# First two heads of a hashed attention: whole bit sums in one PSUM bank, and another order for the first scores, transposes and marks

**Trace summary.** How to read it: one execution, slowest core, us unless ns; L and a number is a source line. 1 busy time by engine, 2 the same in 40 slices (tenths; PEclk the granted TensorE clock), 3 DMA queues, 4 the chain that set the end, 5 groups by cost and what they waited for, 6 DMA issues and landing times.

```text
span 623.2 us, 10326 instructions
## 1 busy us (share of the span) xinstructions
PE 614.6 (99%) x3370; PEld 537.3 (86%) x3370; DVE 449.1 (72%) x846; ACT 392.5 (63%) x732; POOL 205.8 (33%) x186
## 2 busy tenths in 40 slices
PE   8899999999999999999999999999999999999997
PEld 5899999999999988888888888888888888888886
DVE  6799999998989968976565555676666676746562
ACT  6788979898988856664454444565555355545452
POOL 7449788898877710000000000000000032323330
PEclk9999999999999999999999999999999999999999
DMA  6676878877787222320000000011110023231321
GB/s 189 179 181 152 211 191 213 195 183 181 173 212 168 58 77 73 102 85 18 0 1 0 1 0 2 17 52 52 51 52 17 1 67 95 63 97 51 82 70 52
DMA packets 48596, 57.07 MB, mean 92 GB/s; under 512 B 29920, under 2 KB 33072, under 8 KB 48560
## 3 DMA queue, kind: packets, MB, share of 16 engines
q1 hardware_dynamic: 48272, 56.56, 35.1%
q10 hardware_dynamic: 288, 0.06, 0.1%
HBM read 25.29 MB, written 3.19 MB: 46 GB/s over the span
## 4 chain that ended last, share of the span: by engine, by line
PE 97%; DVE 1%; issue 1%; ACT 0%; SPq 0%; DMA 0%; POOL 0%; POOLq 0%
PE pv_out L948 11%; PE out L1362 11%; PE h L390 10%; PE probs_t L925 10%; PE acc L1169 7%; PE acc L1171 7%; PE acc L1170 7%; PE h L371 7%; PE h L373 7%; PE h L372 7%; PE scores L909 5%; PE scores L910 5%; PE probs_t L958 1%; PE probs_t L884 1%; PE probs_t L885 1%
## 5 line engine op out<-in xcount | busy, mean ns | idle before, releaser
L818 DVE TENSOR_TENSOR pt_lo<-probs_t,pt_hi 128x512 fp32r<-128x512 f32 x144 | 94.3, 682 | 21.8 <-ACT pt_hi L710 21.4
L1214 POOL TENSOR_TENSOR st<-st 128x1 f32<-128x1 f32 x12 | 10.0, 832 | 284.4 <-DVE st L1309 284.4
L1046 ACT ACTIVATE u_sb<-h 128x512 f32<-128x512 f32 x48 | 28.7, 598 | 112.4 <-PE h L373 112.4
L710 ACT ACTIVATE pt_hi<-probs_t 128x512 fp32r<-128x512 f32 x144 | 80.1, 593 | 27.2 <-PE probs_t L925 27.2
L812 DVE TENSOR_SCALAR_CACHE_REDUCE held<-scores 128x768 f32<-128x768 f32 x96 | 90.9, 948 | 3.8 <-PE scores L910 3.8
L694 ACT ACTIVATE probs<-held,nmax 128x768 f32<-128x768 f32 x96 | 89.9, 936 | 4.2 <-DVE held L812 4.0
L948 PE MATMUL pv_out<-pt_hi,v_hl 128*128 128x256 f32 x288 | 75.3, 296 | 0.0
L948 PE MATMUL pv_out<-pt_lo,v_hl 128*128 128x256 f32 x288 | 71.5, 282 | 0.0
L925 PE MATMUL probs_t<-id_sb,probs 128*128 128x128 f32 x576 | 70.7, 272 | 0.1
L1124 DVE TENSOR_SCALAR u_sb<-u_sb 128x512 f32<-128x512 f32 x48 | 20.5, 426 | 66.5 <-ACT u_sb L1046 66.4
L909 PE MATMUL scores<-k_hl,q_hh 128*128 128x384 f32 x192 | 65.0, 338 | 3.1 <-DMA k_hm<-marks 2.1
(11 more groups left out here) (135 smaller groups left out, 1499.3 us busy)
## 6 DMA issues: line engine op xcount, KB each, us to landing
w_raw<-in_w SPq DMA_DIRECT2D x16, 512.0 KB, 4.2
q_hh<-qk_hi SPq DMA_DIRECT2D x31, 192.0 KB, 4.7
qk_raw<-in_qk_t SPq DMA_DIRECT2D x15, 384.0 KB, 5.1
w_raw<-in_w SPq DMA_DIRECT2D x16, 256.0 KB, 2.6
v_raw<-in_v SPq DMA_DIRECT2D x16, 192.0 KB, 3.7
k_hm<-qk_hi SPq DMA_DIRECT2D x16, 192.0 KB, 5.4
moved<-pv_sb SPq DMA_DIRECT2D x16, 192.0 KB, 4.2
inv_all<-inv_rows SPq DMA_DIRECT2D x16, 192.0 KB, 4.5
```

Source lines behind the costliest of these rows:

```text
L818: nc.vector.tensor_tensor(blocks(pt_lo, jj, g), bankful(g), blocks(pt_hi, jj, g), ALU.subtract).then_inc(s_pl[g], 1)
```

**Old kernel.**

- time, median of 3 runs: 625.8 us (625.34 to 627.69)
- the profiled execution's own time: 625.04 us
- its span: 623.2 us
- TensorE busy (PE): 614.6 us, 99%
- VectorE busy (DVE): 449.1 us, 72%
- ScalarE busy (ACT): 392.5 us, 63%
- GpSimd busy (POOL): 205.8 us, 33%
- granted TensorE clock, mean: 0.999

**Reference program.**

```python
q_bits = (np.einsum('bhsd,dk->bhsk', q, proj) > 0)      # 6 bits for each query
k_bits = (np.einsum('bhsd,dk->bhsk', k, proj) > 0)      # 6 bits for each key
mask = q_bucket[:, :, :, None] == k_bucket[:, :, None, :]   # buckets: the bits as a number
scores = np.where(mask, scale * np.matmul(q, k.transpose(0, 1, 3, 2)), -1e9)
attn = softmax(scores)
x = np.matmul(attn, v)                 # 16 heads (2 x 8) of 768 rows by 64
x = x.transpose(0, 2, 1, 3).reshape(1536, 512)
h = x @ w_in;  x = (h * tanh(softplus(h))) @ w_out          # 512 -> 2048 -> 512
h = x @ w_in2; x = layer_norm(h * softmax(h)) * g @ w_out2  # 512 -> 1024 -> 512
```

**Patch.** It touches the first two heads only, and the constants.

- Bit sums: one group of six matmuls into the bank of the attention output, with zero-padded projections, so that the second half of the sequence lands 64 rows below the first and all passes add up in the bank. The bits are then one comparison with zero; the copy of the negated lower sums goes away. The comparison is one for both halves.
- Head 0: VectorE instead of ScalarE prepares the projection. The upper score passes of the first two tiles stand ahead of the wait for the marks. The parts of q are put in place in two halves, so that the first three tiles need only the first half. One key mark block moves from GpSimd to ScalarE. The upper part of k is copied by GpSimd instead of a DMA. The first load of v is issued later.
- Warm-up matmuls: 11 and 7 instead of 15 and 16.
- Head 1: its bit sums stand between the transposes of the first and of the second tile; its bits and marks are made before the remaining lower parts of the first pair; its query marks are written in place by VectorE, and only the key marks go by DMA (2 instead of 4).

The diff, cut to its core:

```diff
+            p_low = sb(att, "p_low", [P, DH + P], F32R)
+            p_up = sb(att, "p_up", [P, DH + 2 * P], F32R)
+            p_up_halves = p_up[:, DH:].rearrange("p (a n) -> p a n", a=2)
+            minus_lo = bits[DH:DH + BITROWS]
...
+            po_bank = att.enter_context(nc.psum_tensor("pv_out", [P, 512], F32))
+            po = po_bank[:, 0:2 * P]
...
+            first_bits = po_bank[:, 0:HALF]
...
+                    second = isinstance(i, int) and i == 1
                     for half in range(2):
                         cols = slice(HALF * half, HALF * half + HALF)
-                        for to, row in ((q_lm, MARKS * half), (k_hm, 32 + MARKS * half)):
+                        for to, row in ((k_hm, 32 + DH * half),) if second else ((q_lm, MARKS * half),
+                                                                                  (k_hm, 32 + MARKS * half)):
                             sp.dma_start(to[DH:DH + MARKS, s, cols].bitcast(F32),
                                          marks[row:row + MARKS].bitcast(F32)).then_inc(s_md, 16)
...
-                load_v(0, 0)
                 load_qk(1, 1)
                 sp.dma_start(id_sb[:], ident).then_inc(c_id, 16)
-                sp.wait_ge(s_hi, 1)
-                sp.dma_start(q_hh[DH:P, 0].bitcast(F32), qk_hi[0:DH, 0].bitcast(F32)).then_inc(s_dh0, 16)
-                sp.dma_start(k_hm[0:DH, 0].bitcast(F32), qk_hi[DH:P, 0].bitcast(F32)).then_inc(s_dh0, 16)
+                for half, ready in enumerate((s_hi0, s_hi)):
+                    cols = slice(HALF * half, HALF * half + HALF)
+                    sp.wait_ge(ready, 1)
+                    sp.dma_start(q_hh[DH:P, 0, cols].bitcast(F32),
+                                 qk_hi[0:DH, 0, cols].bitcast(F32)).then_inc(s_dh0[half], 16)
+                load_v(0, 0)
...
+            def mark_rows(row, half):
+                rows = slice(row + DH * half, row + DH * half + MARKS)
+                return bits[rows], factor[2][rows], factor[3][rows]
+            def marks_at(tile, s, half):
+                return tile[DH:DH + MARKS, s, HALF * half:HALF * half + HALF]
...
+                pool.wait_ge(s_hi0, 1)
+                pool.wait_ge(s_hi, 1)
+                nc.gpsimd.tensor_copy(k_hm[0:DH, 0], qk_hi[DH:P, 0]).then_inc(s_first, 1)
                 pool.wait_ge(s_lo0, 1)
-                pool.wait_ge(s_lo, 1)
-                nc.gpsimd.tensor_copy(q_lm[0:DH, 0], qk_lo[0:DH, 0]).then_inc(s_first, 1)
-                pool.wait_ge(s_first, 1)
+                nc.gpsimd.tensor_copy(q_lm[0:DH, 0, 0:HALF], qk_lo[0:DH, 0, 0:HALF]).then_inc(s_first, 1)
+                pool.wait_ge(s_first, 2)
+                pool.wait_ge(s_bit, 1)
                 pool.wait_ge(c_first, 16)
-                first_marks(pool, nc.gpsimd, k_hm, 32)
+                from_, f, addend = mark_rows(32, 0)
+                nc.gpsimd.tensor_scalar(marks_at(k_hm, 0, 0), from_, f, addend, ALU.mult, ALU.add).then_inc(s_first, 1)
                 pool.wait_ge(s_first, 3)
                 pool.wait_ge(c_sign, 4)
                 split_qk(1, 1, 0)
-                pool.wait_ge(s_first_a, 3)
-                pool.wait_ge(s_dh0, 2 * LOAD)
                 split_v(0, 0, 0)
...
-                act.wait_ge(c_proj, 16)
                 act.wait_ge(c_sign, 4)
-                act.wait_ge(c_zero, 4)
-                for to in (p_both, p_up):
-                    nc.scalar.activation(to[:, :, 0:BITROWS], proj_raw[:], ACT.Copy, scale=factor[1]).then_inc(c_phi, 1)
+                halves_of = [slice(0, HALF), slice(HALF, SEQ)]
                 for half, ready in enumerate((s_hi0, s_hi)):
-                    cols = slice(HALF * half, HALF * half + HALF)
                     act.wait_ge(ld_first[half], LOAD)
-                    nc.scalar.activation(qk_hi[:, 0, cols], qk_raw[:, 0, cols], ACT.Copy,
+                    nc.scalar.activation(qk_hi[:, 0, halves_of[half]], qk_raw[:, 0, halves_of[half]], ACT.Copy,
                                          scale=factor[0]).then_inc(ready, 1)
                 act.wait_ge(s_hi0, 1)
+                nc.scalar.activation(q_hh[0:DH, 0, 0:HALF], qk_hi[0:DH, 0, 0:HALF], ACT.Copy).then_inc(s_first_a, 1)
                 act.wait_ge(s_hi, 1)
-                nc.scalar.activation(q_hh[0:DH, 0], qk_hi[0:DH, 0], ACT.Copy).then_inc(s_first_a, 1)
-                act.wait_ge(s_bits0, 1)
-                nc.scalar.activation(minus_lo[:], bit_bank(0, 0)[DH:DH + BITROWS], ACT.Copy,
-                                     scale=-1.0).then_inc(s_neg0, 1)
-                act.wait_ge(s_bits, 1)
-                nc.scalar.activation(minus_lo_2, bit_bank(0, 1)[DH:DH + BITROWS], ACT.Copy,
-                                     scale=-1.0).then_inc(s_neg, 1)
                 nc.scalar.activation(k_hl[0:DH, 0], qk_hi[DH:P, 0], ACT.Copy).then_inc(s_first_a, 1)
                 act.wait_ge(s_lo0, 1)
                 act.wait_ge(s_lo, 1)
                 nc.scalar.activation(k_hl[DH:P, 0], qk_lo[DH:P, 0], ACT.Copy).then_inc(s_first_a, 1)
+                act.wait_ge(s_bit, 1)
+                act.wait_ge(c_first, 16)
+                act.wait_ge(c_rows_k, 1)
+                from_, f, addend = mark_rows(32, 1)
+                nc.scalar.activation(marks_at(k_hm, 0, 1), from_, ACT.Identity, bias=addend,
+                                     scale=f).then_inc(s_first_a, 1)
+                nc.scalar.activation(q_hh[0:DH, 0, HALF:SEQ], qk_hi[0:DH, 0, HALF:SEQ], ACT.Copy).then_inc(s_first_a, 1)
+                nc.scalar.activation(q_lm[0:DH, 0, HALF:SEQ], qk_lo[0:DH, 0, HALF:SEQ], ACT.Copy).then_inc(s_first_a, 1)
                 exp(0, 0)
                 exp(0, 1)
...
+                dve.wait_ge(c_proj, 16)
+                nc.vector.tensor_scalar(p_up_halves[:, :, 0:BITROWS], proj_raw[:], factor[1], None,
+                                        ALU.mult).then_inc(c_phi, 1)
                 dve.wait_ge(c_phi, 1)
-                nc.vector.scalar_tensor_tensor(out=p_both[:, :, DH:DH + BITROWS], in0=proj_raw[:], scalar=factor[1],
-                                               in1=p_both[:, :, 0:BITROWS], op0=ALU.mult,
+                nc.vector.scalar_tensor_tensor(out=p_low[:, DH:DH + BITROWS], in0=proj_raw[:, 0], scalar=factor[1],
+                                               in1=p_up_halves[:, 0, 0:BITROWS], op0=ALU.mult,
                                                op1=ALU.subtract).then_inc(c_plo, 1)
...
+                def first_bit(i):
+                    dve.wait_ge(s_bits, i + 1)
+                    if i == 1:
                         dve.wait_ge(s_mk0, 2)
                         dve.wait_ge(s_first, 3)
-                    upto(s_mk, dve, i - 1)
-                    nc.vector.tensor_tensor(bits[0:BITROWS], bit_bank(1, 0)[0:BITROWS], minus_lo[:],
+                        dve.wait_ge(s_first_a, 4)
+                    nc.vector.tensor_scalar(bits[0:FIRST_ROWS], first_bits[0:FIRST_ROWS], 0.0, None,
                                             ALU.is_gt).then_inc(s_bit, 1)
+                def query_marks(i, half):
+                    dve.wait_ge(s_bit, i + 1)
+                    from_, f, addend = mark_rows(0, half)
+                    nc.vector.tensor_scalar(marks_at(q_lm, i, half), from_, f, addend, ALU.mult,
+                                            ALU.add).then_inc(s_mk1 if i else s_mk0, 1)
...
-                for half, (neg, to, from_, done) in enumerate(((s_neg0, bits[0:BITROWS], minus_lo[:], s_bit0),
-                                                               (s_neg, bits_2, minus_lo_2, s_bit))):
-                    dve.wait_ge(neg, 1)
-                    nc.vector.tensor_tensor(to, bit_bank(0, half)[0:BITROWS], from_, ALU.is_gt).then_inc(done, 1)
                 dve.wait_ge(c_rows, 1)
                 dve.wait_ge(c_first, 16)
-                first_marks(dve, nc.vector, q_lm, 0)
+                first_bit(0)
+                for half in range(2):
+                    query_marks(0, half)
+                nc.vector.scalar_tensor_tensor(out=p_both[:, :, DH:DH + BITROWS], in0=proj_raw[:], scalar=factor[1],
+                                               in1=p_up_halves[:, :, 0:BITROWS], op0=ALU.mult,
+                                               op1=ALU.subtract).then_inc(c_both, 1)
+                nc.vector.tensor_copy(p_both[:, :, 0:BITROWS], p_up_halves[:, :, 0:BITROWS]).then_inc(c_both, 1)
                 row_max(0, 0)
                 row_max(1, 1)
                 row_max(2, 0)
...
+                            start = first and p == 0
+                            if start:
+                                row_max(n + 3, jj + 3)
                             probs_lo(t, jj, 0)
-                            row_max(n + 3, jj + 3)
+                            if start:
+                                first_bit(1)
+                                mark(1)
+                            else:
+                                row_max(n + 3, jj + 3)
                             if p == 2:
```

(157 more changed lines are left out.)

34 lines of the change are left out of this document (14 added, 20 removed).

**Estimate beforehand.** TensorE was taken to bound the kernel from head 1's first scores on; 5 us earlier there, against added matmuls, VectorE work and up to 0.5 us of trailing, gave 4.4 us off: 621.4 us, range 619.8 to 623.6 us.

**After the run.** Change in run time: -0.36%.

The changed kernel takes 623.83 us (median; 623.22 to 625.87) against 626.59 us for the kernel before (625.34 to 628.51), timed side by side. The ratio is 0.9964, with a 95% interval of 0.9953 to 0.9975: faster, by 2.3 to 2.8 us, where 4.4 us were forecast. A run's mean granted TensorE clock reads either 0.999 to 1.000 or 0.996 to 0.997, and the median is 1.6 to 2.3 us longer with the lower reading, which 2 of the 14 runs of the changed kernel have and 17 of the 35 runs of the kernel before whose clock is on record. At the higher reading the changed kernel takes 623.75 us and the kernel before 625.53 us (10 runs) or 625.33 us (8 runs of another series), so that like compared with like gives 1.6 to 1.8 us. Why the kernel before has the lower reading more often is not shown.

What follows compares the result with a forecast made beforehand.

Steps and rivals of the forecast that it cites:

- TensorE sets the end: Steady stretch, 30 to 40 us: TensorE busy 10.00 of 10.00 us, VectorE 8.62; only an earlier start of head 1's scores counts.
- these come 5 us earlier: Head 1's first scores, at 23.41 us before, were to start 5 us earlier in all.
- 2 us from head 0: Head 0's start: one copy fewer, earlier projection, marks over three engines, upper passes first; first maximum 2 us earlier.
- 2 us from earlier marks of head 1: Head 1's marks: made about two VectorE operations earlier, some 2 us.
- 1 us from two DMAs fewer: From head 1's marks to its scores, 4.7 us with four DMAs: two fewer save about 1 us.
- VectorE then trails by up to 0.5 us: VectorE's queue of maxima and lower parts, 86% busy in the steady stretch, falls behind by up to 0.5 us.
- its rival: VectorE or GpSimd holds head 1 at the old 23.4 us; time 626.5 us; within 0.5% had chance 0.17.
- the additions: Costs set against the 5 us: two more bit-sum matmuls a head, about 1 us further VectorE work at the start.
- the layers behind simply shift: Layers after the attention: they move earlier with the 4.4 us expected off the end.

**Why the gain was real, and about half of the forecast.**

The forecast said: TensorE sets the end; it waits only before head 1's first scores; these come 5 us earlier (2 us from head 0, 2 us from earlier marks of head 1, 1 us from two DMAs fewer), VectorE then trails by up to 0.5 us, and 4.4 us come off the end, to 621.4 us (range 619.8 to 623.6). The terms add up to 4.5; the last 0.1 us has no term of its own. Measured were 623.83 us and a ratio of 0.9964 (0.9953 to 0.9975), a gain of 2.3 to 2.8 us, or 1.6 to 1.8 us between runs with the same mean granted clock, and the time just outside the range.

In the profiled executions head 1's first scores came 2.23 us earlier and not 5. The three terms measured +1.30 us (head 0), +2.24 us (from the first maximum to the marks, 5.75 instead of 7.99 us) and -1.30 us (from the end of the marks to the scores, 6.01 instead of 4.71 us).

**Right: where the time comes from, the direction, and the earlier marks.** TensorE's wait of 2.11 us for head 1's mark DMA is gone, and from 20 to 25 us it is busy for 5.00 us where it was busy for 2.89. The marks, made two VectorE operations earlier, gave 2.24 us where 2 had been expected.

**Main cause of the shortfall, and the step that failed: writing head 1's query marks in place was to save 1 us and lost 1.3 us, because VectorE became what head 1 waits for.** The forecast let VectorE trail by up to 0.5 us, from its load of 86% in the steady stretch. That was the wrong stretch. From 15 to 20 us VectorE had been busy for 4.89 of 5 us already before the change, and from 8 to 15 us it now is for 6.07 of 7 us (4.72 before); TensorE waits 1.89 us for it at 19.7 us. The forecast had named this as its rival, with all of the gain gone; it came true in part, with the scores at 21.18 us and not at the old 23.4 us. The work that the change adds is the joint projection (which only head 2's bit sums need), 1.07 us, ahead of the first maximum, and the two query mark blocks of head 1 in place, 1.54 us together, at 17.3 us.

The runs show it. With these query marks sent by DMA again, and nothing else changed, TensorE's transposes of the third pair of tiles, from which it runs without a gap for some 50 us, came 12.44 us behind the first maximum instead of 13.63 us, and the kernel took 622.28 us instead of 623.83 (623.75 at the same mean granted clock). The intervals of these two ratios overlap (0.9925 to 0.9964 and 0.9953 to 0.9975). With one weight load issued later in both kernels they do not: 0.9914 (0.9897 to 0.9930) with the query marks by DMA and 0.9952 (0.9935 to 0.9969) without, 620.69 against 622.40 us at the same clock. With the blocks only moved back in VectorE's queue, the 1.89 us wait fell to 0.20 but 0.94 us of waiting came up one step later; the transposes stayed at 13.63 us and the time at 624.12 us. So it is the amount of VectorE's work, and this change of order did not help. About 0.57 us of the 1.54 us was VectorE standing still beside GpSimd, as the last section shows.

**Why two DMAs fewer saved nothing.** All that lay between the end of the marks and the scores had been read as the price of four DMAs. Once the marks are made early (15.2 instead of 18.7 us), the DMAs run beside TensorE's other work: with all four in place TensorE waited 0.25 us for the last one, which is all that fewer of them could have saved there.

**Too large: 2 us for head 0.** The first maximum came 1.30 us earlier in the profiled executions, and 0.4 to 1.3 us from any trace of the old start to any of the new one. With that joint projection moved behind the first three maxima it came another 0.46 us earlier, counted from the comparison ahead of it. The forecast had listed that work among the additions without seeing that it stands between the first scores and the first maximum. Nothing of the 0.46 us reached the third pair's transposes, and the time (623.55 us) did not move measurably.

**Incomplete: the layers behind simply shift.** The layers do (their first matmul comes 1.26 us earlier and the end 1.2 us), but the attention behind 25 us does not: TensorE's lead of 2.33 us there shrinks to those 1.26 us. TensorE lost 1.74 us from 75 to 100 us, and 1.00 us before the change, so it had not run without a gap before either. A weight load of 512 KB in head 4 makes these waits: moved to head 14, TensorE is busy for 25.00 of 25.00 us there, in the kernel before as in the changed one, and 0.29 instead of 1.07 us of the lead is given back in the traces. The times neither confirm nor exclude a share of this size, since with the load moved in both the changed kernel stands at 0.9966 of the one before, against 0.9964. With head 1's query marks by DMA, moving the load took 622.28 to 620.69 us, at a ratio to the kernel before of 0.9914, a gain of 5.4 us where 4.4 us had been forecast.

**Not tried:** how the advance of head 0 divides between the earlier bits, the three-way split of the marks and the upper passes ahead of the wait; whether the 11 instead of 15 warm-up matmuls are why the matmuls of the first bit sums take 0.52 instead of 0.34 us in some executions, which moves the first maximum by up to 0.7 us; and why the kernel before shows the lower mean granted clock (0.996 to 0.997) in 17 of 35 runs and the changed kernel in 2 of 14.

**What to carry to other kernels.**

Taking a DMA off a chain by doing its work on a compute engine pays only where that engine has slack in that very stretch; read the engine's busy time there, not in the steady state, and read whether the DMA still ends a wait once its source is ready earlier. Where a wait moved to the next step after a reorder, as here, the queue was full, and taking work out of it helped. A lead won at the start lasts through a stretch bound by TensorE only as far as loads and the chains behind them are early too, so look at every stretch in which TensorE is busy for less than all of its time.

**What the runs showed of the hardware.**

VectorE's mark blocks vary by a factor of two and more with what GpSimd does. The block of 108x384 took 0.88 us in the kernel with the joint projection behind the first three maxima, where it started at 14.15 us, early in a GpSimd cast that runs from 13.99 to 14.82 us, and it ended 0.22 us behind the cast. In the changed kernel it started at 14.69 us, late in the same cast (14.12 to 14.95 us), took 0.48 us, and ended 0.21 us behind it. The two blocks of 12x384 took 0.47 and 1.04 us in the changed kernel; the second ended at 18.81 us, 0.22 us behind this GpSimd operation, which had started ahead of it but behind the first, and itself took 1.20 instead of the 1.02 us of its like at 12.15 us:

```profile
17.39 1.20 POOL L583 TENSOR_TENSOR v_hl<-v_raw,v_hl 128x384 fp32r<-128x384 f32 x1
```

That is a block that stands still until GpSimd is done, not one that runs at half speed: of the 144 mark blocks on VectorE in the eight traces of this case, the 16 that met no GpSimd operation took 0.47 us each, and every one of the 82 that took over 0.5 us ended 0.20 to 0.22 us behind the end of a GpSimd operation. The Trainium skill's page "SBUF — State Buffer", section "Who interferes with whom", has VectorE and GpSimd share one pair of ports under an exclusive lock, which a `tensor_scalar` between SBUF tiles can take, and whoever comes second is blocked until the other is done. These ends agree with it. By these traces about 0.57 us of the 1.54 us of head 1's blocks (1.04 less 0.47) was such waiting.

A block of 12 partitions was as dear as one of 108: 0.47 us against 0.48 us for 384 columns each. The marks of head 1 in place thus cost two full operations.
